# Decayed causal attention and two MLPs on one core: the score tiles of two heads packed into 192 columns

### What does this kernel compute?

```python
mag = np.sqrt(a_re * a_re + a_im * a_im)
scale = np.minimum(mag, 0.999) / (mag + 1e-06)
a_re_n, a_im_n = (a_re * scale, a_im * scale)
for t in range(S):
    ar, ai = (a_re_n[:, :, t, :, None], a_im_n[:, :, t, :, None])
    new_re = ar * S_re - ai * S_im
    new_im = ar * S_im + ai * S_re
    kv = np.einsum('bhd,bhe->bhde', k[:, :, t], v[:, :, t])
    S_re, S_im = (new_re + kv, new_im)
    y[:, :, t] = np.einsum('bhd,bhde->bhe', q[:, :, t], S_re)
# x = y as (B, S, H*D)
u = x + (relu(x^T @ w_tok1) @ w_tok2)^T
x2 = u + relu(u @ w_ch1) @ w_ch2
out = x2 + relu(layernorm(x2) * g_ln @ w2_ch1) @ w2_ch2
```

### Which lines change?

Scores: heads are taken in pairs, and a pair uses 192 columns of a bank and not 256. Of a 128x128 score tile the block of late keys (64 to 127) by early queries (0 to 63) is masked to zero anyway, and is not computed any more. The even head puts its early keys in partitions 0 to 63 (128 columns) and its late keys in partitions 64 to 127 (the columns of late queries alone); the odd head puts its early keys in partitions 64 to 127 and its late keys in 0 to 63. That makes four matmuls of 64 keys for two heads (columns 128, 64, 128, 64) where there were two of 128 keys and 128 columns. The mask becomes 192 columns, built on GpSimd, and VectorE masks 384 columns at a time where it had 512.

Outputs: early queries of a head now sum over 64 keys alone (`early`: 64 rows of the array, in the upper or the lower half by the parity of the head), late queries over 128. The order is early matmuls of one parity, late matmuls of four heads, the state's part, a semaphore wait, and the early matmuls of the other parity. As the keys of odd heads lie with their halves swapped, v of the odd heads is loaded a second time in that order: 24 loads more, half as large as those of v.

```diff
+    PH = P // 2
+    PAIR = 3 * PH
-        scratch = alloc(a_ctx, "scratch", [P, 7 * UW + H * D2 + H * P])
+        scratch = alloc(a_ctx, "scratch", [P, 7 * UW + H * D2 + HB * PAIR])
+        v_odd_t = alloc(a_ctx, "v_odd_t", [P, C // 2])
...
+            def load_v_odd(n):
+                if n >= TILES:
+                    return
+                before = max((i for i in range(n) if v_odd_slot(i) == v_odd_slot(n)), default=None)
+                if before is not None:
+                    sp.wait_ge(outputs_ready, 2 * (before + 1))
+                sp.dma_start(v_odd(n), v_odd_cols[n]).then_inc(loaded_v_odd[v_odd_slot(n)], 16)
...
             load_v(1)
+            load_v_odd(1)
             load_v(2)
+            load_v_odd(2)
             load_piece(1)
             load_qk(0)
...
             load_v(5)
+            load_v_odd(5)
...
-                nc.vector.tensor_tensor(masked[:, part * 512:(part + 1) * 512].rearrange("p (h t) -> p h t", h=HB),
-                                        scored(n, part)[:, :].rearrange("p (h t) -> p h t", h=HB),
-                                        causal[:, :].unsqueeze(1).to_broadcast([P, HB, P]), ALU.mult).then_inc(scores_masked, 1)
+                if n == 0:
+                    dve.wait_ge(causal_ready, 3)
+                nc.vector.tensor_tensor(masked[:, part * 2 * PAIR:(part + 1) * 2 * PAIR].rearrange("p (g t) -> p g t", t=PAIR),
+                                        scored(n, part)[:, 0:2 * PAIR].rearrange("p (g t) -> p g t", t=PAIR),
+                                        causal_pair[:, :].unsqueeze(1).to_broadcast([P, 2, PAIR]), ALU.mult).then_inc(scores_masked, 1)
...
-                for g in range(HB):
-                    last = nc.tensor.matmul(scored(n, part)[:, g * P:(g + 1) * P], rows_of(n)[:, part * HB + g, P:2 * P],
-                                            rows_of(n)[:, part * HB + g, 0:P], start=True, stop=True)
+                for g in range(2):
+                    pair = scored(n, part)[:, g * PAIR:(g + 1) * PAIR]
+                    even, odd = (rows_of(n)[:, part * HB + 2 * g + i, :] for i in range(2))
+                    q_odd = odd[:, 0:P].rearrange("p (x t) -> p x t", t=PH)
+                    nc.tensor.matmul(pair[0:PH, 0:P], even[:, P:P + PH], even[:, 0:P], start=True, stop=True)
+                    nc.tensor.matmul(pair[PH:P, PH:P], even[:, P + PH:2 * P], even[:, PH:P], start=True, stop=True)
+                    nc.tensor.matmul(pair[PH:P, :].rearrange("p (x t) -> p x t", t=PH)[:, 0:3:2, :], odd[:, P:P + PH], q_odd, start=True, stop=True)
+                    last = nc.tensor.matmul(pair[0:PH, P:PAIR], odd[:, P + PH:2 * P], odd[:, PH:P], start=True, stop=True)
...
                     pe.wait_ge(loaded_v[v_slot(n)], 16 * sum(v_slot(i) == v_slot(n) for i in range(n + 1)))
+                    pe.wait_ge(loaded_v_odd[v_odd_slot(n)], 16 * v_odd_use(n))
...
-                for h in range(part * HB, (part + 1) * HB):
-                    cols = slice(h * D, (h + 1) * D)
-                    for lo in range(0, P, P // 2):
-                        last = nc.tensor.matmul(y_ps[lo:lo + P // 2, cols], masked[:, h * P + lo:h * P + lo + P // 2], v_head(n, h),
-                                                start=h == 0, stop=n % NT == 0, skip_group_check=True)
+                heads = range(part * HB, (part + 1) * HB)
+                turns = (0, 1) if n % NT and part == 0 else (1, 0) if n % NT else (0,)
+                for h in heads[turns[0]::2]:
+                    last = early(n, h)
+                if n % NT or part:
+                    last.then_inc(early_outputs, 1)
+                for h in heads:
+                    last = nc.tensor.matmul(y_ps[PH:P, head(h)], inner(h)[:, P if h % 2 else PH:PAIR if h % 2 else P], v_rows(n, h),
+                                            start=h == 0, stop=n % NT == 0, skip_group_check=True)
                 if n % NT:
-                    for h in range(part * HB, (part + 1) * HB):
-                        cols = slice(h * D, (h + 1) * D)
-                        for lo in range(0, P, P // 2):
-                            last = nc.tensor.matmul(y_ps[lo:lo + P // 2, cols], rows_of(n)[:, h, lo:lo + P // 2], state[:, n % 2, cols],
-                                                    start=False, stop=True, skip_group_check=True)
-                last.then_inc(outputs_ready, 1)
+                    for h in heads:
+                        for lo in range(0, P, PH):
+                            nc.tensor.matmul(y_ps[lo:lo + PH, head(h)], rows_of(n)[:, h, lo:lo + PH], state[:, n % 2, head(h)],
+                                             start=False, stop=True, skip_group_check=True)
+                    pe.wait_ge(early_outputs, early_before(n) + part + 1)
+                    for h in heads[turns[1]::2]:
+                        last = early(n, h)
+                    last.then_inc(outputs_ready, 1)
...
+            def v_rows(n, h):
+                return v_odd(n)[:, h // 2 * D:(h // 2 + 1) * D] if h % 2 else v_head(n, h)
+
+            def early(n, h):
+                at = slice(h % 2 * PH, (h % 2 + 1) * PH)
+                return nc.tensor.matmul(y_ps[0:PH, head(h)], inner(h)[at, 0:PH], v_rows(n, h)[at, :], start=h == 0, stop=True, skip_group_check=True)
+
+            def early_odd(n):
+                pe.wait_ge(early_outputs, early_before(n) + 1)
+                for h in range(1, H, 2):
+                    last = early(n, h)
+                last.then_inc(outputs_ready, 2)
...
                 last.then_inc(chunk_states, 1)
+                if n % NT == 0:
+                    early_odd(n)
```

More of the change, by code:

```diff
@@ L17, in gated_scan_mixer_mlp_kernel @@
 def gated_scan_mixer_mlp_kernel(nc, q, k, v, a_re, a_im, w_tok1, w_tok2, w_ch1, w_ch2, g_ln, w2_ch1, w2_ch2,
-                                a_pairs, qk_pairs, a_rows, qk_rows, re_rows, v_cols, y_slow, x2_kept_dram, out):
+                                a_pairs, qk_pairs, a_rows, qk_rows, re_rows, v_cols, v_odd_cols, y_slow, x2_kept_dram, out):
     B, H, T, D = q.shape
@@ L83, in gated_scan_mixer_mlp_kernel @@
         ident_r = alloc(ctx, "ident_r", [P, P], F32R)
-        causal = alloc(ctx, "causal", [P, P])
+        causal_pair = alloc(ctx, "causal_pair", [P, PAIR])
         keep = alloc(ctx, "keep", [P, UW])
@@ L126, in gated_scan_mixer_mlp_kernel @@
         khat = scratch[:, 7 * UW:7 * UW + H * D2]
-        masked = scratch[:, 7 * UW + H * D2:7 * UW + H * D2 + H * P]
+        masked = scratch[:, 7 * UW + H * D2:7 * UW + H * D2 + HB * PAIR]
         pair_room = plain_ch2[:, :, :].rearrange("p x c -> p (x c)")
@@ L192, in v_slot, with v_odd_slot, v_odd, v_odd_use @@
             return n % 4 if n < NT else n % 2
+        def v_odd_slot(n):
+            return n % 4 if n < NT else 3
+        def v_odd(n):
+            at = HATS + v_odd_slot(n) * C // 2
+            return v_odd_t[:, :] if v_odd_slot(n) == 3 else hidden_room[:, at:at + C // 2]
+        def v_odd_use(n):
+            return sum(v_odd_slot(i) == v_odd_slot(n) for i in range(n + 1))
         def rows_of(n):
@@ L254, in gated_scan_mixer_mlp_kernel @@
         constants_ready = sem("constants_ready")
+        causal_ready = sem("causal_ready")
+        early_outputs = sem("early_outputs")
         setup_done = sem("setup_done")
@@ L340, in gated_scan_mixer_mlp_kernel @@
         loaded_v = [sem(f"loaded_v{i}") for i in range(4)]
+        loaded_v_odd = [sem(f"loaded_v_odd{i}") for i in range(4)]
         rows_landed = [sem(f"rows_landed{i}") for i in range(3)]
@@ L575, in _ @@
             load_v(0)
+            load_v_odd(0)
             load_look(2)
@@ L578, in _ @@
             load_v(3)
+            load_v_odd(3)
             lay_rows(0, 0)
@@ L587, in _ @@
             load_v(4)
+            load_v_odd(4)
             lay_rows(3, 1)
@@ L606, in _ @@
             load_v(6)
+            load_v_odd(6)
             load_qk(4)
@@ L611, in _ @@
             load_v(8)
+            load_v_odd(7)
             load_piece(7)
@@ L621, in _ @@
                 load_v(n + 2)
+                load_v_odd(n + 1)
                 if j == ST:
@@ L642, in _ @@
         def _(pool):
-            nc.gpsimd.memset(causal[:, :], 1.0).then_inc(constants_ready, 1)
+            nc.gpsimd.memset(causal_pair[:, :], 1.0).then_inc(constants_ready, 1)
             nc.gpsimd.memset(ident[:, :], 0.0).then_inc(constants_ready, 1)
@@ L651, in _ @@
             pool.wait_ge(constants_ready, 7)
-            nc.gpsimd.affine_select(out=causal[:, :], in_=causal[:, :], compare_op=ALU.is_ge, fill=0.0, base=0,
-                                    pattern=[[1, P]], channel_multiplier=-1).then_inc(constants_ready, 1)
+            nc.gpsimd.affine_select(out=causal_pair[:, PH:P], in_=causal_pair[:, PH:P], compare_op=ALU.is_ge, fill=0.0, base=PH,
+                                    pattern=[[1, PH]], channel_multiplier=-1).then_inc(constants_ready, 1)
```

(15 more changed lines are left out.)

### What does the profiler show before the change?

How to read it: one execution, slowest core, us unless ns; L and a number is a source line. 1 busy time by engine, 2 the same in 40 slices (tenths; PEclk the granted TensorE clock), 3 DMA queues, 4 the chain that set the end, 5 groups by cost and what they waited for, 6 DMA issues and landing times.

```text
span 848.2 us, 16402 instructions
## 1 busy us (share of the span) xinstructions
PE 804.6 (95%) x6839; PEld 788.0 (93%) x6839; DVE 468.8 (55%) x811; ACT 407.4 (48%) x746; POOL 27.4 (3%) x39
## 2 busy tenths in 40 slices
PE   0588999999999999999999999999999999999998
PEld 0477999999999999999999999999999999999998
DVE  7998887877667778667724642543133223312122
ACT  8996787777577765677642421322112112211111
POOL 1011010000000000000000000000000000000000
PEclk9999999999999999999999999999999999999999
DMA  9667443443232325122307100000020001000000
GB/s 344 238 173 241 153 132 92 124 152 112 67 102 86 113 86 159 38 86 67 113 21 251 57 1 0 1 1 29 1 84 2 29 29 56 29 1 29 1 29 30
DMA packets 46701, 71.16 MB, mean 84 GB/s; under 512 B 5024, under 2 KB 38048, under 8 KB 46112
## 3 DMA queue, kind: packets, MB, share of 16 engines
q1 hardware_dynamic: 46624, 70.09, 25.8%
HBM read 42.86 MB, written 8.26 MB: 60 GB/s over the span
## 4 chain that ended last, share of the span: by engine, by line
PE 87%; ACT 2%; DMA 1%; DVE 1%; SPq 1%; issue 1%; DVEq 0%; ACTq 0%
PE bank L380 25%; PE bank L382 24%; PE bank L381 24%; PE bank L1885 4%; PE bank L1903 2%; PE bank L1909 2%; PE bank L1922 1%; PE bank L1873 1%; PE bank L1982 1%; DMA v_t<-in_v_cols_dram 1%; SPq L539 1%; PE bank L2055 1%; DMA rows<-hats 1%; PE bank L1863 0%; ACT L685 0%
## 5 line engine op out<-in xcount | busy, mean ns | idle before, releaser
L864 ACT ACTIVATE hidden<-bank 128x384 fp32r<-128x384 f32 x192 | 93.7, 490 | 344.5 <-PE bank L382 344.5
L1435 DVE SCALAR_TENSOR_TENSOR hidden<-bank,hidden 128x384 fp32r<-128x384 f32 x192 | 106.0, 553 | 258.8 <-ACT hidden L864 258.8
L382 PE MATMUL bank<-ch,hidden 128*128 128x384 f32 x576 | 192.7, 335 | 0.0
L380 PE MATMUL bank<-ch,hidden 128*128 128x384 f32 x576 | 192.6, 334 | 0.1
L381 PE MATMUL bank<-ch,hidden 128*128 128x384 f32 x576 | 192.4, 334 | 0.0
L380 PEld LDWEIGHTS bank<-ch,hidden 128*128 128x128 f32 x576 | 108.1, 188 | 0.7 <-issue 0.4
L381 PEld LDWEIGHTS bank<-ch,hidden 128*128 128x128 f32 x576 | 108.1, 188 | 0.0
L382 PEld LDWEIGHTS bank<-ch,hidden 128*128 128x128 f32 x576 | 108.1, 188 | 0.0
L380 PE MATMUL bank<-turned_x,ch 128*128 128x384 f32 x288 | 102.4, 356 | 0.3 <-DVE hidden L1435 0.3
L382 PE MATMUL bank<-turned_x,ch 128*128 128x384 f32 x288 | 96.9, 336 | 0.0
L381 PE MATMUL bank<-turned_x,ch 128*128 128x384 f32 x288 | 96.7, 336 | 0.0
(11 more groups left out here) (182 smaller groups left out, 1326.7 us busy)
## 6 DMA issues: line engine op xcount, KB each, us to landing
rows<-hats SPq DMA_DIRECT2D x120, 128.5 KB, 2.5
a_t<-in_a_rows_dram SPq DMA_DIRECT2D x18, 384.0 KB, 4.2
qk_t<-in_qk_rows_dram SPq DMA_DIRECT2D x18, 384.0 KB, 3.7
v_t<-in_v_cols_dram SPq DMA_DIRECT2D x24, 192.0 KB, 4.0
plain_ch<-in_moe_w_ch_dram SPq DMA_DIRECT2D x6, 768.0 KB, 6.3
out_dram<-x_u SPq DMA_DIRECT2D x24, 192.0 KB, 2.0
x_kept_dram<-x_u SPq DMA_DIRECT2D x18, 192.0 KB, 2.7
x_u<-x_kept_dram SPq DMA_DIRECT2D x18, 192.0 KB, 3.2
```

The lines of the kernel that those rows point to most:

```text
L380: nc.tensor.matmul(ps, lhs_h, rhs_h, start=first, stop=False, skip_group_check=True)
L382: return nc.tensor.matmul(ps, lhs_l, rhs_h, start=False, stop=final, skip_group_check=True)
L864: nc.scalar.activation(hid_h[:, m % NHID, :], hid_ps[m % 2][:, 0:HALF], ACT.Relu).then_inc(hidden_rounded, 1)
L1435: nc.vector.scalar_tensor_tensor(out=hid_l[:, m % NHID, :], in0=hid_ps[m % 2][:, 0:HALF], scalar=0.0, in1=hid_h[:, m % NHID, :].bitcast(F3 ...
```

### How fast was the old version?

| | |
|---|---|
| median of 3 executions | 849.74 us (848.86 to 853.10) |
| profiled execution | 850.02 us, span in the trace 848.2 us |
| PE (TensorE matmul) busy | 804.6 us, 95% of the span |
| DVE (VectorE) busy | 468.8 us, 55% |
| ACT (ScalarE) busy | 407.4 us, 48% |
| chain that ended last | PE 87% of the span |
| mean granted TensorE clock | 0.998 |
| L1885, matmuls of the scores | x352 records, 46.8 us, mean 278 ns; x32 more (tile 2's) 4.0 us |
| L1903, masked scores by v | x768, 31.1 us, mean 226 ns |
| L1368, DVE, the causal mask | x48, 32.3 us, mean 680 ns |

### Did it help?

The kernel now needs 4.2% more time.

The changed kernel takes 886.06 us (median; 883.21 to 888.09), the kernel before 849.71 us on the same chips: ratio 1.0415, 95% interval 1.0393 to 1.0438. It is slower by 36 us.

The account below looks back on a forecast made before the run. TensorE was taken to bound the kernel; 0.07 us score gain against 0.45 us cost gave roughly +0.35 us per part, 17 us over 48 parts, taken as +11 us after batch 0 hiding and overlap: 860.5 us, range 840 to 873.

Parts of the forecast that it names:

- TensorE bounds the kernel there, and the shorter mask is off the path: Batches 1 to 3, 18 tiles: TensorE busy in every slice from the fourth on, VectorE has room, so PE time counts.
- Each change of shape costs 0.10 us, so the outputs pay 0.2 us more for every four heads: Outputs: early matmuls with 64 rows change the array's shape twice more per part, 0.2 us.
- late matmuls in a row add 0.1 us because they lose their overlap: Outputs: late matmuls in a row all use one half of the array, so losing their overlap costs 0.1 us.
- The scores gain a third of the ideal and lose more to the change of shape: Scores, per four heads: a third of the ideal 0.2 us gained, about 0.15 us paid for shape changes in and out.
- Part of the cost is hidden in batch 0, where TensorE has gaps: Batch 0: PE gaps hide part of the 17 us, and overlap may save some, so +11 us was taken.
- The other side, full overlap of the halves at no cost of shape, 841 us: Scores save 0.2 us in each of 48 parts, 64-row shape changes cost nothing: about 841 us; chance of faster 0.26.

### Why was the prediction wrong?

The direction was right (slower), the size was not: 860.5 us was forecast with a range of 840 to 873, and the kernel takes 886.06 us against 849.71.

**Main cause.** The early matmuls of the outputs use 64 rows of TensorE's array and their neighbours 128 or 96. Across each such change the traces show a gap and no overlap, while 128 and 96 rows run side by side. Per tile this puts the early matmuls alone on the path, in stretches of 0.36, 0.59 and 0.36 us, 1.31 us in all, and the outputs of a tile went from 2.00 to 3.43 us. With the early matmuls over all 128 rows, twice the rows and otherwise the same kernel, the outputs took 2.13 us a tile and the kernel 858.4 us: 27.7 of the 36 us are the shape. With the old form of the outputs (an upper and a lower half for each head in turn, both over 128 rows) beside the new scores, it took 854.5 us: 3.9 us are the new order of the outputs, and the last 5 us the new scores with the second copy of v. The clock is not the cause: in batches 1 to 3 it was 1.00 in all these kernels, and there the time rose from 334.8 to 360.4 us and was 340.4 with early matmuls over 128 rows. Nor is the 64-row shape slow by itself: with the late matmuls over 64 rows too, early and late ones overlapped again and the kernel took 875.9 us. The timelines show how. In the changed kernel no matmul of one shape starts beside one of another:

```profile
305.63 0.65 PE L1959 MATMUL bank<-state,rows 96*64 96x48 f32 x13
306.21 0.66 PE L1980 MATMUL bank<-v_odd_t,scratch 64*64 64x48 f32 x8
306.80 0.32 PE L1954 MATMUL bank<-v_t,scratch 128*64 128x48 f32 x2
```

The state's part (L1959) has 0.58 us for 13 instructions, and no early one (L1980) starts beside it; the first comes at 306.21 us, and the next shape (L1954) waits until 306.80. With 128 rows an early and a late matmul start 0.02 us apart.

The Trainium skill, TensorEngine Tiling (Array Packing), section Key Properties, says that changing the tiling mode, not just the tile, drains TensorE, and that different tiles can work in parallel. The trace agrees with both: the gap is about 0.1 us at each change, and the upper and lower halves overlap only within a shape (96 and 128 rows side by side are seen too, the state's part beside late matmuls). The same page of the Trainium skill, section Theoretical Speedup, puts the speedup where one dimension is 64 or less at up to 2x. Nothing of it was gained here: all early matmuls of a group use the same 64 rows and the same 64 columns, so that no two of them run side by side, and an instruction took 0.057 us as it did with 128 rows.

**Point by point.**

- *TensorE bounds the kernel there, and the shorter mask is off the path.* Right. VectorE's masks fell from 32.3 to 26.2 us, 6 us less, and the time went up by 36 all the same.
- *Each change of shape costs 0.10 us, so the outputs pay 0.2 us more for every four heads; and late matmuls in a row add 0.1 us because they lose their overlap.* This is the step that failed. The gap was right (a group of four instructions took 0.36 us and one of eight 0.59, so 0.057 us an instruction and 0.13 us for the change), but the sum took the gap as the whole price of such a group: with the lost overlap 0.6 us a tile, where 1.43 was measured. It left out the time of the early matmuls themselves, 16 instructions at 0.057 us, 0.9 us a tile or 22 us over 24 tiles. While shapes were the same this ran beside the other half; behind a change of shape it stands on the path. And the loss that was charged to late matmuls in a row is small: with equal rows and the same order, the tile took only 0.13 us more than with the halves in turn (2.13 against 2.00).
- *The scores gain a third of the ideal and lose more to the change of shape, 0.08 us net for four heads.* The net was near (up to 0.1 us), its parts were not. The halves overlap almost fully: in batch 0, eight heads of scores took 1.49 us (69.63 to 71.12) where they had taken 1.81 (62.75 to 64.56), 0.16 us for each four heads of the ideal 0.2. Where only four heads stand together, the change of shape in and out took all of it back. With the new scores and the second copy of v, but the old outputs, the kernel was 0.5% slower than before (854.5 us, interval 0.3% to 0.7%).
- *Part of the cost is hidden in batch 0, where TensorE has gaps; so 17 us became 11.* Wrong, and a second miss: the costs listed added up to 0.38 us for four heads, 18 us, and none of it was to be taken off. Batch 0 grew by 9.2 us, 1.5 us a tile, as much as the later tiles. It also ran at a lower granted clock (0.88 on average, before 0.97), but that is the smaller part: with the old outputs beside the new scores the clock was nearly as low there (0.89), and batch 0 took 61.72 us, 2.1 more than before.
- *The other side, full overlap of the halves at no cost of shape, 841 us.* Its first half came true, its second did not.

### What carries over to other kernels?

Before using fewer rows or columns of the array for a matmul, look at what stands on either side: a group of another shape pays the gap (0.13 us here) and, more, its own whole duration, as its neighbours can no longer run beside it. In the timeline, a group that is hidden shows starts that alternate with another line's; count it as free, and count its full length as soon as its shape differs. Fewer rows also saved nothing here, since an instruction of 64 rows and one of 128 both took 0.057 us in their half. So it is worth trying to keep one shape, with zeros in the idle rows; a kernel with zeros was not run, and the one over 128 rows that was run also summed keys that do not belong there.

### What did the runs show of the hardware?

- With equal shapes, matmuls to the lower half start 0.02 us after the first to the upper half although several upper ones stand ahead of them in the program (305.64 and 305.66 us, in the kernel with early matmuls over 128 rows). So alternating the halves by hand was worth only 0.13 us a tile.
- The gap also stands where the shape changes between matmuls that write different banks. From the start of the last scores matmul of a group to the start of the first one of the MLP it was 0.16 us in the changed kernel (64 columns of the array, then 128) and mostly 0.03 us in the kernel before (128 columns on both sides, 96 rows and then 128).
- TensorE's granted clock in batch 0 differed between near-equal programs (columns: window, length, busy time and number of instructions of PE, PEld, DVE, ACT and POOL, granted TensorE clock, DMA share, GB/s):

```profile
44.00:47.00 3.00, 2.68 (x38) 2.39 (x41) 2.59 (x7) 2.97 (x4) 0.00 (x0) 0.81 0.69 184
47.00:50.00 3.00, 3.00 (x60) 2.57 (x52) 2.27 (x4) 0.16 (x1) 0.65 (x1) 0.50 0.50 130
50.00:53.00 3.00, 3.00 (x35) 2.87 (x35) 1.43 (x4) 2.82 (x6) 0.19 (x1) 0.50 0.79 200
53.00:56.00 3.00, 3.00 (x14) 2.56 (x13) 2.80 (x5) 2.94 (x5) 0.00 (x0) 0.50 0.46 188
56.00:60.00 4.00, 4.00 (x111) 3.67 (x109) 2.95 (x3) 1.06 (x5) 0.00 (x0) 0.99 0.40 105
```

This is the changed kernel: from 47 to 56 us the clock is 0.50 (1.2 of 2.4 GHz), where the kernel before had 1.00 all along. TensorE had been busy 3.76 us of the 6 from 38 to 44 us in the changed kernel and 3.23 us in the one before, so these windows do not tell the two apart. Nor is it a fixed property of a program: over six executions of the changed kernel the mean granted clock ran from 0.985 (888.09 us) to 0.994 (883.21 us). What set the clock off stays open.
